# Filler matmuls between the value products of the first attention tile

### What does this kernel compute?

```python
def _attn_ref(q, k, v):
    B, H, S, D = q.shape
    block, window = (32, 16)
    nb = S // block
    scale = 1.0 / np.sqrt(D)
    k_sum = k.reshape(B, H, nb, block, D).max(axis=3)
    v_sum = v.reshape(B, H, nb, block, D).mean(axis=3)
    scores_l = scale * np.matmul(q, k.transpose(0, 1, 3, 2))
    pos = np.arange(S)
    mask_l = np.abs(pos[:, None] - pos[None, :]) < window
    scores_s = scale * np.einsum('bhsd,bhnd->bhsn', q, k_sum) + np.log(block)
    scores_l_m = np.where(mask_l, scores_l, -1000000000.0)
    scores_all = np.concatenate([scores_l_m, scores_s], axis=-1)
    a = np.exp(scores_all - np.max(scores_all, axis=-1, keepdims=True))
    a = a / (np.sum(a, axis=-1, keepdims=True) + 1e-09)
    return np.matmul(a, np.concatenate([v, v_sum], axis=2))
# then x = attention output as 1536 x 512 rows, and
#   h = x @ w_in;  x = (h * cos(h)) @ w_out
#   h = x @ w_in2; out = (h * tanh(softplus(h))) @ w_out2
```

### What was edited?

The fillers write to PSUM bank 4 instead of bank 3; bank 4 is first used by the first product of the feed-forward layer. Eight fillers are put ahead of the value products of pair 0 (`i` = 5), two ahead of those of pair 5 (`i` = 8), and four behind the value products of each of the pairs 0 to 6.

```diff
     WARMUP = 10
     FILL = (0, 5, 1)
+    BRIDGE = (8, 0, 0, 2)
+    BETWEEN = 4
...
             def keep_busy(count):
 
                 for _ in range(count):
-                    nc.tensor.matmul(ps[:, 3, 0:P], warm[:], warm[:], start=True, stop=True)
+                    nc.tensor.matmul(ps[:, 4, 0:P], warm[:], warm[:], start=True, stop=True)
...
                 for c in MEANS.get(i, ()):
                     sum_values(c)
+                if i >= 5:
+                    keep_busy(BRIDGE[i - 5])
                 for j in VALUES[i]:
                     weigh_values(j)
+                    keep_busy(BETWEEN)
             weigh_values(6)
+            keep_busy(BETWEEN)
             transpose_probs(7)
             first_product(0, 0, 2)
```

### What does the profiler show before the change?

The page is one execution under the profiler, slowest core; times in us unless marked ns, Lnnn a source line. Parts: engine busy times, 40 slices in busy tenths (PEclk is TensorE's granted clock), DMA queues, the critical chain, the costliest instruction groups (busy, mean ns, idle before and its releaser), DMA issues.

```text
span 626.9 us, 8951 instructions
## 1 busy us (share of the span) xinstructions
PE 609.9 (97%) x3292; PEld 477.0 (76%) x3292; DVE 472.1 (75%) x840; ACT 319.4 (51%) x628; POOL 247.3 (39%) x230
## 2 busy tenths in 40 slices
PE   8899999999999999999999999999999999999996
PEld 6457777777777777888877777777888888888884
DVE  5438888886776666678888788888888887777775
ACT  5527665567655663334334644544554444544442
POOL 5552878872231122256776423242222222222221
PEclk9759999999999999999999999999999999999999
DMA  8997214111121100122323100000010000100001
GB/s 294 308 321 222 76 53 125 38 38 38 38 61 51 38 17 1 33 79 77 98 100 101 50 1 0 1 1 1 12 56 1 0 1 1 68 0 2 0 1 67
DMA packets 29035, 38.72 MB, mean 62 GB/s; under 512 B 10816, under 2 KB 15424, under 8 KB 28992
## 3 DMA queue, kind: packets, MB, share of 16 engines
q1 hardware_dynamic: 28992, 38.15, 19.5%
HBM read 34.21 MB, written 3.15 MB: 60 GB/s over the span
## 4 chain that ended last, share of the span: by engine, by line
PE 52%; issue 17%; DVE 16%; ACT 9%; POOL 5%; POOLq 0%; DVEq 0%; ACTq 0%
PE ps L692 20%; PE ps L649 8%; PE ps L651 7%; PE ps L650 7%; POOL g_lo L471 4%; DVE arg L950 3%; DVE arg L952 3%; PE ps L577 2%; ACT arg L848 2%; DVE g_raw L1014 2%; PE ps L595 2%; ACT probs L764 2%; DVE arg L946 1%; PE ps L626 1%; DVE turns L943 1%
## 5 line engine op out<-in xcount | busy, mean ns | idle before, releaser
L649 PE MATMUL ps<-x_hi,win_hi 128*128 128x512 f32 x384 | 154.3, 402 | 0.0
L651 PE MATMUL ps<-x_hi,win_lo 128*128 128x512 f32 x384 | 151.0, 393 | 0.0
L650 PE MATMUL ps<-x_lo,win_hi 128*128 128x512 f32 x384 | 150.5, 392 | 0.0
L471 POOL TENSOR_TENSOR g_lo<-g_raw,g_hi 128x512 fp32r<-128x512 f32 x47 | 61.3, 1303 | 196.0 <-ACT g_hi L802 183.9
L467 POOL TENSOR_TENSOR g_lo<-arg,g_hi 128x512 fp32r<-128x512 f32 x48 | 71.5, 1489 | 108.7 <-ACT g_hi L799 108.7
L848 ACT ACTIVATE arg<-arg,bias_halfpi 128x512 f32<-128x512 f32 x48 | 34.7, 724 | 120.8 <-DVE arg L952 120.7
L649 PEld LDWEIGHTS ps<-x_hi,win_hi 128*128 128x128 f32 x384 | 72.3, 188 | 18.6 <-issue 2.2
L651 PEld LDWEIGHTS ps<-x_hi,win_lo 128*128 128x128 f32 x384 | 72.3, 188 | 16.3
L650 PEld LDWEIGHTS ps<-x_lo,win_hi 128*128 128x128 f32 x384 | 72.4, 189 | 15.2
L692 PE MATMUL ps<-wout_hi,g_hi 128*128 128x512 f32 x188 | 74.9, 398 | 4.6 <-POOL g_lo L471 4.5
L692 PE MATMUL ps<-g_hi,wout_hi 128*128 128x512 f32 x192 | 77.6, 404 | 0.6
(11 more groups left out here) (93 smaller groups left out, 998.2 us busy)
## 6 DMA issues: line engine op xcount, KB each, us to landing
win_raw<-w_in_dram SPq DMA_DIRECT2D x32, 256.0 KB, 2.7
wout_raw<-w_out_dram SPq DMA_DIRECT2D x32, 256.0 KB, 3.4
k_t<-k_dram SPq DMA_DIRECT2D x8, 400.0 KB, 8.8
v_rows<-v_dram SPq DMA_DIRECT2D x4, 768.0 KB, 7.2
keys_ring<-kw_dram SPq DMA_DIRECT2D x16, 192.0 KB, 2.9
v_ring<-vw_dram SPq DMA_DIRECT2D x16, 192.0 KB
out_dram<-result SPq DMA_DIRECT2D x12, 256.0 KB, 2.2
q_ring<-q_dram SPq DMA_DIRECT2D x16, 128.0 KB, 2.6
```

The source lines that it names most:

```text
L471: nc.gpsimd.tensor_tensor(g2_lo[n % 3][:], g_raw[n % 2][:], g2_hi[n % 3][:].bitcast(F32), ALU.subtract).then_inc(g_lo_done, 1)
L649: nc.tensor.matmul(dst, win_hi[c][:, k, :], x_hi[t][k][:], start=(k == 0), stop=False)
L650: nc.tensor.matmul(dst, win_hi[c][:, k, :], x_lo[t][k][:], start=False, stop=False)
L651: last = nc.tensor.matmul(dst, win_lo[c][:, k, :], x_hi[t][k][:], start=False, stop=(k == KD - 1))
```

### How long did it take before?

| what | value |
|---|---|
| median of 3 executions | 624.46 us (624.25 to 628.67) |
| profiled execution, its own time | 628.65 us |
| its span | 626.9 us |
| TensorE busy | 609.9 us (97%) |
| VectorE busy | 472.1 us (75%) |
| ScalarE busy | 319.4 us (51%) |
| GpSimd busy | 247.3 us (39%) |
| mean granted TensorE clock | 0.981 |

### What was expected?

The prediction took TensorE's chain between 20 and 48 us, slowed by a half clock, as the bound. Full-clock gain -9.6 us plus 0.4, 7.9 and 0.4 us gave -0.9 us; with possible drops, 625.0 us, range 621.0 to 631.0.

### What happened to the run time?

New time over old: 1.0042, so close to no change.

| | before | after |
|---|---|---|
| median of 20 executions | 628.61 us (624.25 to 629.61) | 632.21 us (627.2 to 633.37) |
| span of the profiled execution | 626.9 us | 630.7 us |
| its mean granted TensorE clock | 0.981 | 0.992 |

Ratio after to before 1.0042, 95% interval 1.0025 to 1.006: slower by 0.4%, at a higher mean clock (the ratio is estimated over all executions; that of the two medians is 1.0057). The three executions of before that were known ahead of the change had a median of 624.46 us; over 20 it is 628.61 us, so the time to compare with is 628.6.

A forecast was written before the change was run, and what follows sets the result against it.

The forecast's parts named there:

- the wait ahead of the fourth pair: 1.4 us wait before the fourth pair, said to hang on VectorE, not TensorE's clock; faster transposes lengthen it by about 0.4 us.
- the level that the forecast started from: Whole kernel before the change: the median of three known executions, 624.46 us, 4.2 us below the profiled execution.
- the drop of the clock: At the fourth pair's wait: whether the clock holds was left open; a drop with later recovery would cost 2 to 3 us.
- nearly nothing: Whole kernel: the likeliest change, giving 625.0 us; chance of staying within 1% was 0.82.
- the gap of 4.2 us: Profiled execution (628.65 us) above the median: the median run may lose less to the clock, leaving less to win.
- the full-clock sum: First tile's attention, 20 to 48 us, full clock throughout: -9.6 + 0.4 + 7.9 + 0.4 = -0.9 us.
- The place of the drop: The fourth pair's wait, growing to nearly 2 us, with no filler for over 4 us around it.
- a recovery some microseconds later: After a possible drop at the fourth pair's wait, the clock returns; drop and recovery together cost 2 to 3 us.
- 0.8 us for the rest: Eight fillers ahead of the first pair, +0.4 us, and the longer wait ahead of the fourth pair, +0.4 us.
- nineteen groups of small products: In the first tile's slow stretch: each gains 0.44 us at full clock, 8.4 us in all.
- The price of a filler: On TensorE's path: 0.26 us each at the full clock, 0.46 us at half clock.
- The worst case named: Clock stays at half despite the fillers, 14 us more, 638.7 us; chance of slower by over 1% was 0.14.

### Why was the prediction wrong?

**The cause.** Thirty of the 38 fillers lie on TensorE's path and cost about what the full clock gives back; the other eight mostly fill a wait. Then, in 14 of 20 executions by their mean clock, the clock falls all the same, in the profiled one in the wait ahead of the fourth pair's value products, which the fillers leave open, and that costs 4.8 us more. With the same fillers and that wait filled by seven more, the kernel took 627.76 us at a clock of 1.00, just as the six executions of the changed kernel at 1.0 (627.2 to 627.9 us); the other fourteen took 632.4 us in the mean. Against 628.6 us before, the two groups are 1 us faster and 3.8 us slower, and the 0.4% is their mix.

**What failed, in numbers.** The forecast was 625.0 us, and 632.2 us was measured, 7.2 us more. Of these, 4.2 us are the level that the forecast started from (624.46 us, where 20 executions gave 628.61 us). The other 3 us are the drop of the clock: the forecast change was +0.5 us, with a drop held possible at 2 to 3 us, and the measured one was +3.6 us, with a drop of 4.8 us in 14 of 20 executions.

**The level was the larger step that failed.** 625.0 us was "nearly nothing" on a median of 624.46 us, of three executions of which two showed the rare short reading. The profile ahead of the change, at 628.65 us, was the usual case: 24 of the 31 later executions of before lie between 628 and 629.6 us. The prediction saw the gap of 4.2 us and read it as less to win in the median execution. That may hold for the short executions, whose later fellows show a mean clock of 0.991 in place of 0.981 (none of them has a trace), but those are few; the profile was to be taken as the level. From 628.6 us the full-clock sum of -0.9 us gives 627.7 us, and the drop at its measured price 632.5 us.

**The place of the drop was right, its price was the other step that failed.** The prediction named the wait ahead of the fourth pair, nearly 2 us with over 4 us free of fillers around it, and it came so: 1.8 us of waiting, then 0.50. It put "a recovery some microseconds later" at 2 to 3 us. The clock stayed at half from 33.3 to 43.5 us, 10.2 us, and the term measured 4.8 us (632.4 less 627.6). In that stretch the fillers themselves cost 0.50 us each (the prediction had 0.46) in place of 0.27, so eight of them made the low stretch longer by almost 2 us without bringing the clock back before it ended. Shorter drops do occur: without the fillers ahead of the pairs, and with four behind each, the clock was low from 24.6 to 28.0 us.

**The sum with a full clock was right, in part by luck.** It said -0.9 us (9.6 us gained, 7.9 us for thirty fillers on the path, 0.8 us for the rest). Measured: 627.6 against 628.6 to 628.8 us, about -1. The gain was counted on nineteen groups of small products; the chain of before has eighteen between 23 and 46.8 us, where the clock came back (the prediction read 46.6), and with eighteen the sum is -0.4 us, so small errors cancelled. The prediction laid the wait ahead of the fourth pair on VectorE alone, where the row of before names ScalarE's copy of the transposed weights; the wait grew by 0.4 us, from 1.4 to 1.8 us, as said. The price of a filler was right at the full clock: with both waits filled, two fillers behind each pair in place of four saved 2.5 us, where 14 x 0.26 us less 1.2 us of longer waits gives 2.5.

**The size and the worst case.** The change is within 1%, as was held likeliest. The worst case named, half clock all through at 638.7 us, did not come in any of the 20 executions; with the eight fillers ahead of the first pair and the two ahead of the sixth left out, two of ten executions took 637 us.

**What the prediction took over unasked** is that fillers between the pairs are needed to hold the clock. The runs do not bear this out. With the eight ahead of the first pair and eight in the fourth pair's wait, and none behind the pairs, the clock stayed at 1.00 through 20 to 50 us in the profiled execution, and the kernel took 623.53 us, 0.9917 of before (0.9891 to 0.9942, four executions). With the eight ahead of the first pair alone the clock held for 8 us on small products and fell only in the fourth pair's wait, then 2.3 us long; that kernel took 627.39 us, the same as before. One trace shows a limit: with both waits filled, and two fillers behind each pair, 1.2 us of waiting was left, and the clock fell 2.7 us after that wait with TensorE busy in between. Eight of the ten executions of that kernel show no drop.

In the kernel before, a stretch of small products without a gap shows the other half of this (stretch, length, then busy time and count of TensorE, its weight loads, VectorE, ScalarE and GpSimd, the clock, DMA share, GB/s):

```profile
35.00:40.00 5.00, 5.00 (x44) 2.76 (x44) 1.65 (x9) 1.28 (x3) 4.12 (x5) 0.50 1.05 393
```

TensorE is busy for all of the 5 us and stays at half. The same kind of products ran at 1.00 from 31 to 37 us with the two waits filled and no fillers behind the pairs, where the clock was full as they began.

What stays open: why a wait of 1.8 us is followed by a drop in some executions and not in others, and why some drops end after a little over 3 us and others after 10 us or more. The Trainium skill ("TensorE: Matmul & The Clock Gate", Part 1) says that the clock gate has two states, half and full rate. The traces agree: 0.50 and 1.00, and between them only stretches that hold a change. The Trainium skill (same page and part) also says that the moment at which the clock rises after a kernel's start varies between runs of the same kernel. No trace here shows that rise; what varied here was a drop in mid-kernel, which six executions of twenty do not have. What sets its moment was not tried.

### What carries over to other kernels?

Put filler matmuls into waits first, not between work: as far as they fit into a wait they cost nothing and kept the clock here, while behind busy products each costs its length (0.26 us here) and buys nothing while the clock is full. Whether fillers behind products end a drop sooner stays open: one group of four lay in a drop that lasted from 24.6 to 28.0 us, two groups in one that lasted 10.2 us. After filling one wait, look in the chain for the next one that opens on another engine, since the faster TensorE lengthens it (from 1.4 to 1.8 us here) and the clock can fall there. Take the level of the kernel before from the executions whose clock the profile shows, and not from a median of three when they lie 4 us apart.

### What did the hardware show?

- Small float32 products on parts of the array (64x64, 96x64, 24x64) and transposes kept a full clock for 6 us without a filler (31 to 37 us with the two waits filled and no others, clock 1.00), but did not raise a low one: 0.50 from 32 to 42 us with TensorE busy throughout, with the eight ahead of the first pair alone.
- Waits of 1.8 and 2.3 us among such products had a drop to 0.50 in them, at 33.3 and at about 30 us. How often differs: 14 of 20 executions of the changed kernel, and not in the profiled execution without the ten fillers ahead of the first and the sixth pair, where a wait as long left the clock at 1.00.
- A drop can also come after a wait, with TensorE busy again: in the kernel before at 22.9 us, 1.2 us after a wait of 1.7 us, and with both waits filled and two fillers behind each pair at 35.3 us, 2.7 us after a wait of 1.2 us.
- The mean clock of an execution goes with its time in these two kernels: 0.981 with 628.8 us and 0.991 with 624.2 us before, 0.992 with 632.4 us and 1.0 with 627.6 us after. It does not settle the time: with the eight fillers ahead of the first pair alone, executions at 0.986 took 627.05 to 629.83 us.
